# The first expert's first layer in two passes of 128 slots, with products of constants ahead of it, and an earlier read of the guard's word

### Which function is being tuned?

```python
S_re, S_im = (new_re + kv, new_im)                       # scan, B=2, H=8, S=768, D=48
y[:, :, t] = np.einsum('bhd,bhde->bhe', q[:, :, t], S_re)
...
logits = x @ w_gate                                      # N=1536 tokens, D=384, E=8, F=1024
expert_idx = np.argmax(logits, axis=1)
...
h = np.maximum(np.einsum('ecd,edf->ecf', disp, w1), 0.0)
y = np.einsum('ecf,efd->ecd', h, w2)
...
xn = x / rms * rms_g                                     # d_ff = 1536
return (silu * val @ w_out).astype(np.float32)
```

### Which lines change?

TensorE runs 30 products of two constant bf16 tiles (128x128 weights, 256 moving columns) into bank 5 after the word `more` is known and before the first block is turned. The first expert's first layer is then done twice over its 8 groups: for slots 0 to 127 as soon as that block is ready, and for slots 128 to 255 afterwards, with the second block's transposes between groups 2 and 3 of the first pass. The results of groups 4 to 7 go to the upper halves of the same four banks. ScalarE and VectorE take out a group's 256 columns after its second pass. The first pair of experts stands outside the loop. VectorE reads `safe` into a register right after it has written it, and not after the scan.

```diff
+        def hidden_rows(f, first):
+            at = f // 4 * MW if first else 0
+            return bank[f % 4][:, at:at + MW]
...
+        WARM = 30
...
             dve.tensor_copy(safe[:], least[0:1, 1:2]).then_inc(s["safe_ready"], 1)
+            dve.wait_ge(s["safe_ready"], 1)
+            ok = dve.value_load(safe[0:1, 0:1], min_val=0, max_val=1)
...
             scores_of(NC - 1)
-            ok = dve.value_load(safe[0:1, 0:1], min_val=0, max_val=1)
             with dve.If(ok < 1):
...
+            def warm(n):
+                for _ in range(n):
+                    pe.matmul(bank[5][:, 0:MW], ones[:], slot_no[:], start=True, stop=True)
+            pe.wait_ge(s["consts_ready"], ROUTE_CONSTS)
             pe.wait_ge(s["more_ready"], 1)
...
+            def hidden(f, n, at, cols):
+                fs = slice(f * P, (f + 1) * P)
+                return split_product(bank[f % 4][:, at:at + cols.stop - cols.start],
+                                     [(lambda a, m=m: W1[:, a, m, fs], lambda a, m=m: XDT[:, n, a, m, cols])
+                                      for m in range(KM)])
+            def expert(i, n, first=False, last=False):
+                if first:
+                    for j in range(MB):
+                        pe.wait_ge(s["xdt_ready"], j + 1)
+                        for f in range(FT):
+                            if j == 0:
+                                pe.wait_ge(s["w1_ready"], f + 1)
+                            elif f >= 4:
+                                pe.wait_ge(s["h_ready"], f - 3)
+                            done = hidden(f, n, f // 4 * MW + j * P, slice(j * P, (j + 1) * P))
+                            if j == MB - 1:
+                                done.then_inc(s["h_done"], 1)
+                            elif f == 2:
+                                turn_land(0, 0, [1])
+                else:
...
-            turn_land(0, 0)
-            with pe.Fori(0, E // 2 - 1) as i:
+            warm(WARM)
+            turn_land(0, 0, [0])
+            expert(0, 0, first=True)
+            expert(0, 1)
+            with pe.Fori(1, E // 2 - 1) as i:
                 expert(i, 0)
                 expert(i, 1)
```

More of the change, by code:

```diff
@@ L764, in xn_high @@
                                    scale=rms_g[:, m:m + 1]).then_inc(s["xn_high"], 1)
-            def expert(i, n, last=False):
+            def expert(i, n, first=False, last=False):
                 if last:
@@ L773, in expert @@
                     act.wait_ge(s["h_done"], nth(i, n, FT, f + 1))
-                    act.activation(HT[:, 0, f, :], bank[f % 4][:, 0:MW], ACT.Relu).then_inc(s["h_high"], 1)
+                    act.activation(HT[:, 0, f, :], hidden_rows(f, first), ACT.Relu).then_inc(s["h_high"], 1)
                     if last and FT - 1 - TO <= f < FT - 1:
@@ L790, in expert @@
                                   YS[:, n, j]).then_inc(y_stored[n], 16)
-            with act.Fori(0, E // 2 - 1) as i:
+            expert(0, 0, first=True)
+            expert(0, 1)
+            with act.Fori(1, E // 2 - 1) as i:
                 expert(i, 0)
@@ L1230, in expert @@
                     dve.wait_ge(s["h_high"], nth(i, n, FT, f + 1))
-                    dve.scalar_tensor_tensor(out=HT[:, 1, f, :], in0=bank[f % 4][:, 0:MW], scalar=0.0,
+                    dve.scalar_tensor_tensor(out=HT[:, 1, f, :], in0=hidden_rows(f, first), scalar=0.0,
                                              in1=HT[:, 0, f, :].bitcast(fp32), op0=ALU.max, op1=ALU.subtract)\
@@ L1247, in expert @@
                     dve.tensor_copy(YS[:, n, j, :], bank[4 + j][:, 0:DM]).then_inc(s["y2_evac"], 1)
-            expert(0, 0)
+            expert(0, 0, first=True)
             link(dve.tensor_scalar(keep, pos, float(CAP), None, ALU.is_lt))
@@ L1558, in split_product, with turn_land @@
                 return last
-            def turn_land(i, n):
-                for j in range(MB):
+            def turn_land(i, n, blocks=range(MB)):
+                for j in blocks:
                     pe.wait_ge(landed[n % 2][j], (i + n // 2) * 16 + 16)
@@ L1579, in turn_xn, with expert @@
                             last.then_inc(s["xn_turned"], 1)
[L1581 to L1590, removed]
+            def hidden(f, n, at, cols):
[3 more added lines that the diff above has]
+                                      for m in range(KM)])
+            def expert(i, n, first=False, last=False):
+                if first:
[12 more added lines that the diff above has]
+                else:
+                    pe.wait_ge(s["xdt_ready"], nth(i, n, MB, MB))
+                    for f in range(FT):
+                        pe.wait_ge(s["w1_ready"], nth(i, n, FT, f + 1))
+                        if f >= 4:
+                            pe.wait_ge(s["h_ready"], nth(i, n, FT, f - 3))
+                        hidden(f, n, 0, slice(0, MW)).then_inc(s["h_done"], 1)
                 if not last:
```

### Where does the old version spend its time?

One profiled execution on the slowest core, in us unless ns is written; L12 is line 12 of the kernel. 1 busy time (PEld: TensorE's weight loads), 2 busy tenths in 40 slices (PEclk: granted clock), 3 DMA queues, 4 the chain that ended last, 5 costly groups with the idle time before them and its releaser, 6 DMA issues.

```text
span 635.0 us, 9863 instructions
## 1 busy us (share of the span) xinstructions
PE 516.4 (81%) x3833; PEld 503.1 (79%) x3833; DVE 403.9 (64%) x696; ACT 273.3 (43%) x527; POOL 62.8 (10%) x82
## 2 busy tenths in 40 slices
PE   0039704139999982799999999999999999999998
PEld 0039604127999971699999999999999999999997
DVE  4999999998687857488888886555023413421321
ACT  4932126369323233466667766455025203501320
POOL 2000000001000002111761002221100010000000
PEclk9999997659999995699999999999999999999999
DMA  8990000123633215677698872611000010000001
GB/s 331 327 187 1 1 0 1 53 96 150 174 88 86 74 42 160 201 236 243 173 289 299 261 253 108 205 46 37 26 13 0 1 38 2 1 13 26 1 0 38
DMA packets 55742, 67.95 MB, mean 107 GB/s; under 512 B 27424, under 2 KB 45216, under 8 KB 55184
## 3 DMA queue, kind: packets, MB, share of 16 engines
q1 hardware_dynamic: 49712, 56.87, 29.7%
q0 software_dynamic: 2880, 7.30, 3.6%
q10 hardware_dynamic: 3104, 3.16, 1.5%
HBM read 53.14 MB, written 14.17 MB: 106 GB/s over the span
## 4 chain that ended last, share of the span: by engine, by line
PE 72%; DVE 4%; ACT 3%; DMA 1%; issue 1%; DVEq 0%; POOL 0%; POOLq 0%; ACTq 0%
PE bank L1557 34%; PE bank L1643 12%; PE bank L1601 11%; PE bank L1411 3%; PE bank L1455 3%; PE bank L1487 2%; PE bank L1490 1%; PE bank L1341 1%; PE bank L1437 1%; DMA arena<-x_scratch,src_i 1%; ACT arena L613 1%; PE bank L1471 1%; PE bank L1566 1%; DVE arena L929 1%; PE bank L1576 1%
## 5 line engine op out<-in xcount | busy, mean ns | idle before, releaser
L1317 DVE TENSOR_TENSOR HF<-arena,bank 128x384 f32<-128x384 f32 x48 | 26.6, 554 | 91.1 <-PE bank L1557 86.7
L1557 PE MATMUL bank<-XNT,WG 128*128 128x384 f32 x432 | 82.9, 335 | 0.0
L1557 PE MATMUL bank<-XNT,WV 128*128 128x384 f32 x432 | 82.6, 334 | 0.0
L814 ACT ACTIVATE arena<-bank 128x384 f32<-128x384 f32 x48 | 23.6, 492 | 134.6 <-PE bank L1557 134.6
L1557 PEld LDWEIGHTS bank<-XNT,WV 128*128 128x128 f32 x432 | 75.6, 188 | 0.0
L1643 PE MATMUL bank<-WO,HT 128*128 128x384 f32 x432 | 75.5, 334 | 0.0
L1557 PEld LDWEIGHTS bank<-XNT,WG 128*128 128x128 f32 x432 | 75.5, 188 | 0.0
L1643 PEld LDWEIGHTS bank<-WO,HT 128*128 128x128 f32 x432 | 74.9, 188 | 0.0
L1557 PE MATMUL bank<-XDT,W 128*128 128x256 f32 x576 | 72.5, 287 | 1.6 <-DVE XDT L1191 1.3
L1557 PEld LDWEIGHTS bank<-XDT,W 128*128 128x128 f32 x576 | 71.8, 196 | 2.2 <-issue 2.2
L1341 PE MATMUL bank<-ident,arena 128*96 128x128 f32 x192 | 28.6, 320 | 53.5 <-DVE arena L918 53.1
(11 more groups left out here) (190 smaller groups left out, 842.6 us busy)
## 6 DMA issues: line engine op xcount, KB each, us to landing
S<-in_moe_w_dram SPq DMA_DIRECT2D x32, 768.0 KB, 7.1
kh_scratch<-arena SPq DMA_DIRECT2D x4, 1152.0 KB, 4.1
arena<-kh_scratch SPq DMA_DIRECT2D x6, 576.0 KB, 4.8
y_scratch<-arena ACTq DMA_DIRECT2D x16, 192.0 KB, 5.8
arena<-in_a_re_dram SPq DMA_DIRECT2D x4, 576.0 KB, 7.4
arena<-in_a_im_dram SPq DMA_DIRECT2D x4, 576.0 KB, 8.4
arena<-in_q_dram SPq DMA_DIRECT2D x4, 576.0 KB, 13.5
arena<-in_k_dram SPq DMA_DIRECT2D x4, 576.0 KB, 17.1
```

Source lines behind the costliest of these rows:

```text
L814: act.activation(SG[:, f % 2, :], bank[2 + f % 2][:, 0:TB], ACT.Silu)\
L1317: dve.tensor_tensor(HF[:, f % 2, :], SG[:, f % 2, :], bank[4 + f % 2][:, 0:TB], ALU.mult)\
L1557: last = pe.matmul(to, l, r, start=(n == 0), stop=(n == len(steps) - 1))
```

### How long did it take before?

| | before |
|---|---|
| median of 3 runs | 636.99 us (635.62 to 637.4) |
| profiled execution | 636.7 us, span 635.0 us |
| PE busy in the span | 516.4 us (81%) |
| DVE busy, ACT busy | 403.9 us (64%), 273.3 us (43%) |
| granted clock 240 to 245, 245 to 250, 250 to 255, 255 to 260 us | 0.53, 0.50, 0.50, 0.50 |
| granted clock 260 to 265, 265 to 270 us | 0.58, 1.00 |
| PE busy in 250 to 255, 255 to 260, 260 to 265 us | 0.00, 1.81, 4.99 us |
| chain that ended last | PE 72%; of it line 1557 34%, 1643 12%, 1601 11% |

### What did the forecast say?

TensorE was taken to bound the kernel from the first expert on. Some 5.5 us gained, against a second pass of about 8.7 us and 0.4 us of transposes, ended the layer some 3.5 us later: 640.5 us, between 634 and 646.

### Faster or slower?

Change in run time: +0.88%.

| | before | after |
|---|---|---|
| median | 637.40 us (635.62 to 638.15, 5 runs) | 642.43 us (642.20 to 643.34, 5 runs) |
| profiled execution | 636.7 us, span 635.0 us | 642.2 us, span 640.5 us |
| first expert's first layer, first product to the transposes behind it | 260.01 to 270.54 us | 259.57 to 276.01 us |
| products in it | 72 of 256 columns | 144 of 128 columns |

The ratio of after to before is 1.0088 (95% interval 1.0067 to 1.0109): the kernel is slower by 5.0 us in the medians, 5.5 us in the spans.

A forecast was written before the change was run, and what follows sets the result against it.

The forecast's parts named there:

- TensorE bounds the kernel: Whole program: TensorE is busy without a gap after 260 us, so the first expert's first layer's end moves the program's end.
- the splitting work stayed hidden: Second pass: VectorE and ScalarE split one weight tile per group, and this hides behind the pass of about 8.7 us.
- a product of 128 columns costs 121 ns: First expert's first layer: weight loads set the pace, 121 ns per narrow product, so each pass costs about 8.7 us.
- narrow products overlap fully and cost 65 to 80 ns: Layer's products, rival: float32r weight loads overlap fully, VectorE's nearly 1 us per group ends the second pass; about 634 us.
- they run as two fp32 slots each: Layer's products, rival for the worse: narrow float32r products run at the fp32 rate; about 655 us, chance 0.15.
- the layer starts some 3 us earlier: First expert's first layer: its start moves from 260.0 to about 257.0 us.
- the 30 constants would be through before the first block landed: Ahead of the layer: constants should raise the clock before the first block lands, by 255.49 us; transposes then run sooner.
- the half-clock start goes: Start of the first expert's first layer: the 1.9 us lost to half clock go.
- The forecast of 3.5 us: End of the first expert's first layer: some 3.5 us later than before, with the second block's transposes inside, 0.4 us.
- the guard's read: VectorE's queue: the read, 0.55 us, leaves the routing's path.
- the forecast's 1.9 us: Layer before the change: 10.70 us from a half-clock start, against 8.79 us for the same 72 products at full clock.

### Why was the prediction right, and what was mis-sized in it?

**The main cause.** The change doubles the products of a layer whose price does not follow the columns. With 128x128 float32r weights a product took 112 ns at 128 moving columns, 113 ns at 64 and 111 ns at 192, against 121 ns at 256; with weights half as wide, the same 128 columns took 61 ns. So up to 192 columns the load of the full weights, not the data that moves past them, sets the pace, and 72 more products add 8 us. With the second pass undone and everything else of the change kept, the kernel took 635.74 us, 6.7 us less than after the change and a ratio of 0.9978 (0.9968 to 0.9988) to the kernel before.

**That TensorE bounds the kernel, so the end of this layer moves the end of the program: right.** The layer's end moved from 270.54 to 276.01 us, by 5.47 us, and the span from 635.0 to 640.5 us. It held in other forms too: with one pass the layer ended 0.95 us sooner than in the kernel before and the span was 1.0 us shorter; with 72 half-wide products added to the two passes the layer ended 10.56 us later and the span was 10.5 us longer. In the second pass ScalarE waited 0.2 us in each group for TensorE, so the splitting work stayed hidden, as forecast.

**That a product of 128 columns costs 121 ns, scaled from 96-wide fp32 weights that took 91 ns: right in mechanism, 9 ns too dear.** It cost 112 ns. The layer's 144 products took 16.1 us instead of the 17.4 that the estimate gives. The rival that narrow products overlap fully and cost 65 to 80 ns fell with this number, and so did the one that they run as two fp32 slots each.

The Trainium skill, page "TensorE: Matmul & The Clock Gate", section "LDWEIGHTS (loading the stationary operand)", gives a load time of the number of weight columns divided by 1.2, in ns; estimates worked out from it are 107 ns for 128 columns and 53 ns for 64. At full clock the traces agree with the first, since products with 128 weight columns came every 112 ns; at a granted clock of 0.50 the same products took 213 ns. The 61 ns with 64 weight columns lie 8 ns above the second, but do not confirm it, since 128 moving columns may set them.

The same page of the Trainium skill, section "Back-to-back issue gap", gives about 81 ns for a sustained product of 128 columns. These float32r products took 112 ns, and the measurement decides.

**That the layer starts some 3 us earlier: wrong, and the largest mis-sized term.** It started at 259.57 us, 0.44 us earlier. The forecast took for granted that the 30 constants would be through before the first block landed. But the first of them ran at 252.88 us, 4.2 us after the word they wait for was written (the chain of waits shows this time as "issue", so what TensorE does in it stays open), and the first transposes followed only at 257.91 us. Without the constants they began at 254.74 us. The word `more` was written 0.7 us sooner (at 248.51 us and not 249.22 us; 0.5 to 0.7 us in the five kernels with the earlier read of the guard, a read of 0.55 us). No run moved the read alone, and here the time gained ended in this queue too.

**That the half-clock start goes: right.** The granted clock over 260 to 265 us rose from 0.58 to 1.00. The constants are worth more than was forecast, though: without them the two-pass form took 655.85 us, because the clock stayed at 0.50 (1.2 GHz) through 31 us of narrow products, 213 ns each.

**The sum.** Measured by parts: start 0.44 us earlier; 72 products of 112 ns (8.06 us) in place of the old layer's 10.53 us, 2.47 us less; the second block's transposes inside the layer, 0.27 us; the second 72 products, 8.06 us. Together 5.4 us, against 5.5 measured. The forecast of 3.5 us counted about 3 us too much gain for the start (with the guard's read) and 1.3 us too much cost for the products. These two errors partly cancel, so part of the forecast's nearness is luck.

### What carries over to other kernels?

Before you cut a matmul's moving columns to start earlier, price the narrower product from a row whose weight load is as wide: once the load sets the pace, each extra pass costs nearly a full one. Products of constants can pay for themselves by the clock alone, but look at when they can first be issued and at what they hold back: with one pass kept, the constants and the earlier read together brought 0.22%, although the layer then began 0.86 us later. No run separates the two, but the layer itself became 1.8 us shorter, at full clock from its first product.

### What did the runs show that was not expected?

- A gapless stream of narrow float32r products does not have to bring the clock up. In the two-pass form without constants the granted clock was 0.50 from 255 to 290 us, with TensorE busy all the time from 260 us, and 0.93 over 290 to 300 us, when products of 384 columns ran. In the kernel after the change, where the clock rose while the 256-column constants ran, the same 128-column products kept it at 1.00 for the whole layer. In the kernel before, the layer's 256-column products also began at 0.50, and the clock was 0.58 over 260 to 265 us and 1.00 over 265 to 270 us, so the forecast's 1.9 us could not show what the narrow ones lose. No run shows what makes the difference.
- The full clock did not always last. In the one run with passes of 64 and 192 columns, which began the layer at 1.00, the clock was 0.84 over 260 to 265 us and 0.50 over 265 to 275 us, and the kernel took 648.96 us, 6.5 us more than with passes of 128 and 128 columns. Why it fell there was not tested.
